# Order of loads, bank copies and sums around a change of block in a fused attention and two-layer MoE kernel

## The diff under test

On the queue of the loads, at a change of block, the loads of stage n+2 are issued after three stores in place of five, and the other three stores follow. On ScalarE the first part of the split of the next weights goes behind the copies of P5 and P6. On VectorE the sum C12 goes ahead of the low parts of the next weights. In stage 0 alone P4 goes ahead of P2; with this the load for stage 2 waits for P2, and ScalarE's Mish of C21 goes ahead of its copies of the last Y.

```diff
@@ load_W
                 elif n == 1:
                     sp.wait_ge(h_ready, FIRST)
+                elif n == 2:
+                    sp.wait_ge(bank_b_done, 3)
                 else:
                     sp.wait_ge(bank_a_done, 4 * (n - 1))
@@ the queue of loads and stores
                 if n > 0 and j == 0:
-                    for i in ORDER[:5]:
+                    for i in ORDER[:3]:
                         store(st - 1, i)
                 if n + 2 < NSTEP:
                     load_W(n + 2)
                     load_O(n + 2)
                 if n > 0 and j == 0:
-                    store(st - 1, ORDER[5])
+                    for i in ORDER[3:]:
+                        store(st - 1, i)
@@ ScalarE
                 take_p(n, "P1")
                 O_high(n)
-                if n + 1 < NSTEP:
-                    W_high(n + 1, 0)
                 take_p(n, "P5")
                 take_p(n, "P6")
                 if n + 1 < NSTEP:
+                    W_high(n + 1, 0)
                     W_high(n + 1, 1)
@@ ScalarE
                 G_high(n, "C22")
+                mish(n, "C21")
                 if n == 0:
                     take_y(TILES - 1)
-                mish(n, "C21")
                 mish(n, "C11")
@@ VectorE
                 O_lower(n)
+                sum12(n)
                 if n + 1 < NSTEP:
                     W_lower(n + 1)
-                sum12(n)
@@ TensorE
             down_a(FIRST - 1)
+            product(0, "P4")
             product(0, "P2")
-            product(0, "P4")
```

## The program it belongs to

```python
q_s = softmax(q, axis=-1);  k_s = softmax(k, axis=2)
kv  = einsum('bhsd,bhse->bhde', k_s, v)
x   = einsum('bhsd,bhde->bhse', q_s, kv)      # to [2304, 512]
h   = x @ w_in;  r = maximum(h, 0);  y = (s * r * r + b) @ w_out    # 512 -> 2048 -> 512
h2  = y @ w_in;  g = h2 * tanh(log(1 + exp(h2)))                    # Mish
out = g @ w_out
```

## The kernel as it stood

| what | value |
|---|---|
| median of three runs | 837.72 us |
| the profiled execution, time | 838.56 us |
| the profiled execution, span | 836.7 us |
| TensorE busy | 826.4 us (99%) |
| VectorE busy | 443.9 us (53%) |
| ScalarE busy | 386.9 us (46%) |
| GpSimd busy | 112.3 us (13%) |
| mean DMA rate | 64 GB/s |
| granted TensorE clock, all slices | 0.9 or more |

### One profiled run, no edit

How to read it: one execution, slowest core, us unless ns; L and a number is a source line. 1 busy time by engine, 2 the same in 40 slices (tenths; PEclk the granted TensorE clock), 3 DMA queues, 4 the chain that set the end, 5 groups by cost and what they waited for, 6 DMA issues and landing times.

```text
span 836.7 us, 10832 instructions
## 1 busy us (share of the span) xinstructions
PE 826.4 (99%) x4366; PEld 709.9 (85%) x4366; DVE 443.9 (53%) x653; ACT 386.9 (46%) x656; POOL 112.3 (13%) x127
## 2 busy tenths in 40 slices
PE   8999999999999999999999999999999999999998
PEld 6788888888888889988888888988889889888896
DVE  6887656554455446543537555545455545445442
ACT  6654433332333234333236556656456655455552
POOL 5100000000000000010001231321131221131110
PEclk9999999999999999999999999999999999999999
DMA  9922201111111000000011311213411312321202
GB/s 260 343 48 57 57 12 37 42 42 35 35 36 35 14 9 18 18 22 1 1 50 29 98 51 62 90 51 100 127 51 51 101 51 89 113 76 51 76 26 76
DMA packets 88658, 53.13 MB, mean 64 GB/s; under 512 B 46112, under 2 KB 78880, under 8 KB 88608
## 3 DMA queue, kind: packets, MB, share of 16 engines
q1 hardware_dynamic: 87648, 51.33, 21.1%
q10 hardware_dynamic: 960, 1.11, 0.5%
HBM read 47.71 MB, written 4.72 MB: 63 GB/s over the span
## 4 chain that ended last, share of the span: by engine, by line
PE 92%; DMA 2%; DVE 2%; ACT 1%; POOL 1%; issue 1%; SPq 0%; DVEq 0%
PE banks L1086 24%; PE banks L1068 24%; PE banks L1143 21%; PE banks L1119 19%; PE banks L1051 2%; DMA W_raw<-in_moe_w_in_dram 2%; PE banks L1025 1%; PE banks L1038 1%; DMA k_raw<-in_k_dram 0%; ACT W_hi L576 0%; PE banks L1005 0%; ACT G L689 0%; ACT hbuf L682 0%; DVE qsum L800 0%; POOL W_raw L502 0%
## 5 line engine op out<-in xcount | busy, mean ns | idle before, releaser
L1143 PE MATMUL banks<-O_hi,G 128*128 128x512 f32 x576 | 198.0, 392 | 0.0
L1086 PE MATMUL banks<-g,wout_hi 128*128 128x512 f32 (+1 forms) x640 | 183.3, 371 | 0.0
L1086 PEld LDWEIGHTS banks<-g,wout_hi 128*128 128x128 f32 x640 | 115.1, 189 | 19.9
L1143 PEld LDWEIGHTS banks<-O_hi,G 128*128 128x128 f32 x576 | 108.1, 188 | 19.4
L1068 PE MATMUL banks<-xhi,win_hi 128*128 128x512 f32 (+1 forms) x320 | 122.8, 384 | 0.0
L1068 PE MATMUL banks<-xhi,win_lo 128*128 128x512 f32 (+1 forms) x320 | 117.9, 369 | 0.0
L1086 PE MATMUL banks<-g,wout_lo 128*128 128x512 f32 (+1 forms) x320 | 117.8, 368 | 0.0
L1068 PE MATMUL banks<-xlo,win_hi 128*128 128x512 f32 (+1 forms) x320 | 117.8, 368 | 0.0
L1119 PE MATMUL banks<-X_hi,W_hi 128*128 128x384 f32 x336 | 113.9, 339 | 3.0 <-ACT cbuf L667 1.1
L855 DVE SCALAR_TENSOR_TENSOR g_raw<-g_raw,s_col 128x512 f32<-128x512 f32 (+1 forms) x80 | 56.1, 701 | 111.4 <-ACT g_raw L595 111.2
L595 ACT ACTIVATE g_raw<-banks 128x512 f32<-128x512 f32 (+1 forms) x80 | 44.3, 554 | 151.8 <-PE banks L1086 151.0
(11 more groups left out here) (102 smaller groups left out, 1124.4 us busy)
## 6 DMA issues: line engine op xcount, KB each, us to landing
O_raw<-in_moe_w_out_dram SPq DMA_DIRECT2D x24, 512.0 KB, 3.4
W_raw<-in_moe_w_in_dram SPq DMA_DIRECT2D x24, 256.0 KB, 2.7
W_raw<-in_moe_w_in_dram SPq DMA_DIRECT2D x48, 128.0 KB, 2.8
out_dram<-xy SPq DMA_DIRECT2D x18, 256.0 KB, 2.5
kbuf<-in_k_dram SPq DMA_DIRECT2D x24, 144.0 KB, 3.1
g_flat<-in_v_dram SPq DMA_DIRECT2D x24, 144.0 KB, 3.2
win_raw<-in_moe_w_in_dram SPq DMA_DIRECT2D x3, 1024.0 KB, 11.7
wout_raw<-in_moe_w_out_dram SPq DMA_DIRECT2D x3, 1024.0 KB, 13.2
```

The costliest lines, as they stand in the source:

```text
L1086: last = nc.tensor.matmul(Y[i][:, 0:w], a[:, f, cols], g[:, slot(c), m, 0:w], start=(f == 0 and n == 0), stop=(f == FC - 1 and n == XPASS ...
L1143: last = nc.tensor.matmul(Z[i], G[n % 2][:, f, a, cols], w[n % 3][:, f, :], start=(j == 0 and f == 0 and m == 0), stop=(j == NJ - 1 and f ...
```

## Measured

Change in run time: -0.67%.

The changed kernel takes 831.67 us (median of 6 runs, 831.3 to 832.39); beside it the kernel before took 837.08 us (6 runs, 836.5 to 839.07). The ratio is 0.9933, 95% interval 0.992 to 0.9946: 5.4 us faster. The profiled execution has a span of 829.9 us against 836.7.

A forecast was written before the change was run, and what follows sets the result against it. TensorE was taken to bound the second half; its losses of 2.1, 1.6 and 2.4 us sum to 6.1, less 0.7 kept back gives 5.4 us gained: predicted 832.3 us, range 830.9 to 835.0.

The forecast's parts named there:

- TensorE bounds the second half, and only its waits count: Second half: TensorE's matmuls follow without a gap, 15.64 us per regular stage; only its waits, around block changes, count.
- Sum 6.1 us, less 0.7: Losses of 2.1 us (stage 1), 1.6 (two stages), 2.4 (eight stages); 0.7 kept for give-back and small hitches; gain 5.4.
- A regular stage has no gap: Regular stages of the second half: 15.64 us each, TensorE's matmuls following one another without a gap.
- The change cuts this three times: Chain from late weights to TensorE: earlier load, copies of P5 and P6 not behind late weights, C12 not behind VectorE's 2 us split.
- The load starts some 2.5 us earlier: At two block changes the weight load no longer waits for the bank copies of Z0 and Z1, starting some 2.5 us earlier.
- P4 ahead of P2 in stage 0 hides the Mish; G's low part C22 gives back about 0.2 us: Stage 0: Mish emptying bank A hidden before next P1; C11 and C22 one product later, about 0.2 us before first down step.
- The risk on the other side: Later VectorE split makes each of 22 regular stages wait 0.4 us, adding 8.8 us, time 841 us; slower given 0.03.

## Looking back

### Why the prediction was right, and where its reasons were off

The prediction was 832.3 us (830.9 to 835.0); 831.67 was measured. The main cause of the 5.4 us: in stage 1 and at the two changes of block, the copy of P5 on ScalarE, which the product P3 needs, and the sum C12 on VectorE, which P2 needs, stood behind splits of weights that came late, and TensorE waited for both. In the kernel before these three places lost 2.1, 1.6 and 2.0 us, in the kernel after 0.3, 0 and 0. With all of the change but the earlier load (five stores ahead of it again) the kernel took 831.56 us, the same as with it, and the two changes of block lost nothing. So there the order on the two engines is enough. In stage 1 a second cause stands beside it: P1 waited for the Mish that empties bank A. With all of the change but the new order of stage 0 (P4 ahead of P2 and what goes with it) stage 1 still lost 0.9 us, and the same 0.9 were left when C12 alone was moved.

- "TensorE bounds the second half, and only its waits count": right. The lost time read from the starts of its matmuls tracks the medians of all seven kernels that have the change or a part of it to 0.2 us.
- "Sum 6.1 us, less 0.7": 5.4 forecast and 5.4 measured, but that they meet so closely is partly luck. The trace of the kernel before shows 6.5 us lost, for the 6.1 leave out 0.45 in stages 2 and 18. The kernel after still loses 0.33. The 0.7 kept back was meant for such residues; what filled it up is that the profiled execution of the kernel before lost some 0.75 us more in the second layer than its median allows, an estimate from 6.49 - 0.33 = 6.16 us in the traces and 5.41 in the medians.
- "A regular stage has no gap": missed in part. Before, three regular stages lost 0.22 to 0.23 us each and a fourth 0.09. In stage 2, VectorE's split ends at 486.26 and C12 begins at 486.19; Mish, the high part of G and the copy of P7 follow on ScalarE, and P4 waits. The timeline of the kernel before (VectorE and ScalarE, then TensorE):

```profile
484.24 2.02 DVE L844 TENSOR_TENSOR W<-W_raw,W_hi 128x1792 fp32r<-128x1792 f32 x1 [3.95 <-ACT W_hi L576]
486.19 0.55 DVE L949 TENSOR_TENSOR hbuf<-banks,cbuf 128x384 f32<-128x384 f32 x1
...
487.76 0.47 ACT L672 ACTIVATE cbuf<-banks 128x384 f32<-128x384 f32 x1
488.28 0.19 PEld L1119 LDWEIGHTS banks<-X_hi,W_hi 128*128 128x128 f32 x1 [0.26 <-ACT cbuf L672]
```

  The loss in regular stages is 0.08 to 0.78 us in the four kernels that keep C12 behind the split, and zero in the four that have it ahead. So the order has a second, small use in regular stages, which the prediction did not name.
- "The change cuts this three times" (earlier load, copies ahead, C12 ahead): each can act, but the prediction gave none of them a size, and they are not three savings that add. At the changes of block the earlier load is a full cure by itself (alone, the kernel took 833.01 us and both changes cost nothing), and so are the two orders together (831.56 us for the change with the load late again). The copies of P5 and P6 ahead of the split, alone, brought nothing: 837.04 beside 837.11 us. C12 ahead, alone, brought 3.4 us (834.1 beside 837.5). The copies pay only once C12 is free too: with C12 alone the two changes of block still lost 0.9 and 1.2 us to P5's copy, and with both orders and the same late load they lost nothing.
- "The load starts some 2.5 us earlier": the issue moved 2.7 us against the products (from 0.06 to 2.73 us ahead of the first product of stage 9, the stage behind the first change), and the data landed in less time besides. GpSimd's first sum followed the first issue by 3.9 us in place of 5.1, with no stores just ahead of it. Together that is 3.9 us.
- "P4 ahead of P2 in stage 0 hides the Mish; G's low part C22 gives back about 0.2 us": right in kind. Without the exchange the kernel took 832.33 us and stage 1 lost 0.87 us; with it, 0.33. What is given back is 0.36 us in place of the 0.2 forecast: 0.12 of pause and a first group of down steps of 1.63 us in place of 1.39. In the kernel after, the low part of C22 starts at 458.61 on VectorE and lasts 0.55 us; the first down step begins 0.1 us after its end:

```profile
459.14 0.12 issue
459.26 1.63 PE banks L1145 x6
```

- The risk on the other side, a late VectorE split that would stall regular stages by 0.4 us each: it did not come. At the first change of block the split ended at 593.05, 9.5 us into the stage, where the estimate was 10; every regular stage in the kernel after takes 15.64 us. Even with the load late again the split ended 11.0 us into that stage, and TensorE did not wait.

### What to carry to other kernels

On an engine that works in program order, ask of each instruction that waits for a distant transfer which urgent, short work stands behind it; put what the bounding engine wants next in front, and the long preparation for a later stage behind. Savings on waits that hang on one late event do not add: one of them may bring nothing alone (the copies here, 837.04 beside 837.11 us) and another may be a full cure, so price a combination by following the chain with each part in place. And measure a pipelined TensorE by the distance between starts of like steps, not by its busy share or by the idle time that is listed.

### What the runs showed of the hardware

Listed idle time understates a pause of TensorE. In the kernel before, the view of waits gives it 3.0 us of waits in the second layer, while starts in the chain give 6.5 us lost. A group of six matmuls of 384 columns takes 1.04 us undisturbed and 1.31 us behind a wait whose listed idle is 0.2 us: a matmul is shown as busy for 0.33 us while the next could follow after 0.17.

GpSimd's sums and VectorE's splits slow each other where they overlap. That happens in most stages of both kernels; in stage 9 the earlier load brought it about. One sum takes 0.74 us alone; the last one of stage 9 took 1.60 us in the kernel after, beside VectorE's split of O, which took 1.80 us where it took 1.23 before. With the load late again the same split took 1.23 us and the sums 0.74. The slowdown cost nothing here: TensorE waited for neither. The Trainium skill, page "SBUF — State Buffer", section "SBUF: two separate sides", says that an operation of VectorE with two inputs in SBUF and one of GpSimd that reads SBUF lock each other out of a shared pair of ports for the whole instruction. The trace agrees in kind: in stage 9 each of the two came out 0.6 to 0.9 us longer, the split having started 0.01 us behind the third sum and the fourth sum inside the split. Later in the same kernel a sum that started 0.08 us behind a split of O (664.40 behind 664.32) took 1.74 us, and the split kept its 1.23: the one that starts later pays. In all three cases the added time is some 0.15 us less than what the other still had to run, so the trace does not show the lock to its full length.
